# Fused attention, mixture of experts and MLP: expert items with the hidden rows turned on VectorE and carried through DRAM

**Profile.** One profiled execution on the slowest core, in us unless ns is written; L12 is line 12 of the kernel. 1 busy time (PEld: TensorE's weight loads), 2 busy tenths in 40 slices (PEclk: granted clock), 3 DMA queues, 4 the chain that ended last, 5 costly groups with the idle time before them and its releaser, 6 DMA issues.

```text
span 947.4 us, 18151 instructions
## 1 busy us (share of the span) xinstructions
PE 894.6 (94%) x6634; PEld 794.9 (84%) x6634; DVE 439.4 (46%) x742; ACT 414.3 (44%) x633; POOL 388.8 (41%) x232
## 2 busy tenths in 40 slices
PE   1879999989999999999999999999999999999996
PEld 1568988978988768889999999998988888898986
DVE  4978898998885332333333233342414141413220
ACT  5789888978773512223232222331323131313221
POOL 7557457657654345947438726800000101010101
PEclk9999999999999999999999999999999999999998
DMA  9714644553294349676276648320101102000000
GB/s 242 145 26 85 120 86 90 111 117 78 69 225 167 122 140 254 152 171 157 69 184 139 166 123 175 78 68 9 42 26 29 39 5 63 1 34 1 34 1 33
DMA packets 190872, 91.78 MB, mean 97 GB/s; under 512 B 166336, under 2 KB 183616, under 8 KB 190784
## 3 DMA queue, kind: packets, MB, share of 16 engines
q1 hardware_dynamic: 158864, 66.40, 29.9%
q10 hardware_dynamic: 28848, 14.69, 6.5%
q0 software_dynamic: 3072, 9.49, 2.6%
HBM read 71.74 MB, written 18.81 MB: 96 GB/s over the span
## 4 chain that ended last, share of the span: by engine, by line
PE 75%; ACT 7%; DVE 5%; issue 4%; POOL 4%; DMA 3%; ACTq 1%; DVEq 0%; POOLq 0%
PE psum L2058 21%; PE psum L2028 12%; PE psum L2006 11%; PE psum L2070 11%; PE psum L459 6%; PE psum L1913 3%; PE psum L1845 3%; DMA arena<-x_by_expert 3%; PE psum L1871 2%; PE psum L1863 2%; PE psum L1882 1%; PE psum L1828 1%; ACTq L1154 1%; ACT arena L893 1%; ACT L1023 1%
## 5 line engine op out<-in xcount | busy, mean ns | idle before, releaser
L2058 PE MATMUL psum<-x2t,ring 128*128 128x512 f32 x864 | 197.5, 390 | 0.7 <-DVE arena L1649 0.7
L2058 PEld LDWEIGHTS psum<-x2t,ring 128*128 128x128 f32 x864 | 162.0, 188 | 34.4 <-DVE arena L1649 1.0
L878 POOL DMA_INDIRECT out_dram<-arena x24 | 23.1, 963 | 305.2 <-ACT arena L1243 305.2
L2028 PE MATMUL psum<-ring,f_ht 128*128 x744 | 135.0, 336 | 1.7 <-DVE f_ht L1669 1.7
L2006 PE MATMUL psum<-ring,f_xt 128*128 x558 | 135.6, 397 | 1.1 <-DVE f_xt L1663 1.1
L2028 PEld LDWEIGHTS psum<-ring,f_ht 128*128 128x128 f32 x744 | 130.5, 188 | 4.8 <-issue 2.6
L459 PE MATMUL psum<-arena 128*128 128x128 f32 x760 | 103.2, 283 | 28.0 <-DVE arena L1265 19.1
L1724 DVE TENSOR_TENSOR ab_f<-psum,a_sb 128x512 f32<-128x512 f32 x48 | 33.2, 692 | 194.9 <-ACT a_sb L1233 194.9
L2006 PEld LDWEIGHTS psum<-ring,f_xt 128*128 128x128 f32 x558 | 102.7, 188 | 22.1 <-issue 1.3
L459 PEld LDWEIGHTS psum<-arena 128*128 128x128 f32 x760 | 87.8, 145 | 36.1 <-POOL arena L704 19.1
L2070 PE MATMUL psum<-wfold_half,ab 128*128 128x384 f32 x576 | 101.0, 335 | 0.0
(11 more groups left out here) (181 smaller groups left out, 1332.7 us busy)
## 6 DMA issues: line engine op xcount, KB each, us to landing
stage<-in_moe_w_dram SPq DMA_DIRECT2D x32, 384.0 KB, 7.3
stage<-in_moe_w_dram SPq DMA_DIRECT2D x8, 1536.0 KB, 8.5
y_dense<-arena ACTq DMA_DIRECT2D x31, 194.0 KB, 3.1
arena<-x_by_expert ACTq DMA_DIRECT2D x112, 48.0 KB, 2.2
arena<-in_a_re_dram SPq DMA_DIRECT2D x24, 192.0 KB, 3.8
arena<-in_a_im_dram SPq DMA_DIRECT2D x24, 192.0 KB, 3.9
arena<-in_q_dram SPq DMA_DIRECT2D x24, 192.0 KB, 3.0
arena<-in_k_dram SPq DMA_DIRECT2D x24, 192.0 KB, 3.8
```

The source lines that it names most:

```text
L2028: last = mm(psum[:, 5, 0:DM], f_ht[x][:, j, :], w2_ring[y][:, bass.ds(pr, 1), j * DM:(j + 1) * DM].rearrange("p o c -> p (o c)"), start=(j ...
L2058: last = mm(psum[:, bank, :], m_half[m][x][:, kc, j * P:(j + 1) * P], x2t[y][:, kc, :], start=(kc == 0 and x + y == 0), stop=(kc == KC - 1 ...
```

**Timings so far.**

- median of 3 runs: 948.9 us
- profiled execution: its own time: 949.5 us
- its span in the profile: 947.4 us
- TensorE matmul busy: 894.6 us (94%)
- VectorE / ScalarE / GpSimd busy: 439.4 / 414.3 / 388.8 us
- granted TensorE clock, mean: 0.99
- DMA moved: 91.78 MB, mean 97 GB/s
- chain that ended last: TensorE 75%, ScalarE 7%, VectorE 5%, DMA 3%

**Computes.**

```python
def _moe_ref(x, w_gate, w1, w2):           # x: 3072 x 384, 8 experts, F = 1024
    expert_idx = np.argmax(x @ w_gate, axis=1)
    ...                                    # gate_w: softmax value of the chosen expert
    for e in range(E):
        mask = expert_idx == e
        xe = x[mask]
        h = np.maximum(xe @ w1[e], 0.0)
        ye = h @ w2[e]
        out[mask] = gate_w[mask, None] * ye

def _moe2_ref(x, w1, w2, w3, w_out):
    a = x @ w1
    b = x @ w2
    h = a * b @ w3
    return h @ w_out

def reference(**kwargs):
    attn_out = _attn_ref(**attn_kwargs)    # gated complex linear recurrence, 4 x 8 heads x 768 x 48
    ...
    x = _moe_ref(x=x, **moe_kwargs)
    return _moe2_ref(x=x, **moe2_kwargs)
```

**Patch.** The eight TensorE transposes of an item go. VectorE turns h straight out of PSUM in 32x32 blocks (`turn_h`) into SBUF; ScalarE's queue writes it to a DRAM buffer of three slots; SyncE reads it back with the blocks exchanged between partitions (`read_h`); ScalarE's relu then moves it from SBUF into the PSUM banks that the transposes filled. `down` runs three items later than `up` (LAG = 3) instead of one. The relu therefore follows the turn. The contraction rows of the weights are numbered (p k) instead of (k p), which makes a partition's weights contiguous in DRAM. The item rows are issued by SyncE instead of ScalarE, with eight row buffers instead of six; the weights from the second expert on are issued by GpSimd in runs of 2 KB; `wfold` is loaded and split last.

```diff
+    h_d = nc.dram_tensor("h_turned", [3 * P, F], fp32).ap()
-        FR = 6
+        FR = 8
         XR = 3
+        HR, HD = 4, 3
+        hb = [cols(wh_at + i * F, F) for i in range(2)]
+        hr = [cols(wh_at + (2 + i) * F, F) for i in range(HR)]
...
+        LAG = 3
...
+            def read_h(i):                                   # SyncE
+                if i >= HR:
+                    sp.wait_ge(relu_done, 2 * (i - HR + 1))
+                sp.wait_ge(h_written[i % HD], h_writes(i))
+                for x in range(NQ):
+                    sp.dma_start(hr[i % HR][x * QP:(x + 1) * QP, :].rearrange("p (s w) -> p s w", s=NQ),
+                                 h_d[i % HD * P:(i % HD + 1) * P, x * 2 * P:(x + 1) * 2 * P].rearrange("(s f) w -> f s w", s=NQ)
+                                 ).then_inc(h_loaded[i % HD], 16)
...
-            load_expert(1)
...
-            for e in range(2, E):
-                load_expert(e)
...
+            for i in range(NS):
+                if i + XR < NS:
+                    load_rows(i + XR)                        # moved here from ScalarE's queue
+                read_h(i)
...
+            def load_next(i, e):                             # GpSimd
+                pool.wait_ge(w_split[i], 2 * e)
...
+                    src = w1[e].rearrange("(p k) f -> p (k f)", k=KC)
...
+                for half in range(2):
+                    nc.gpsimd.dma_start(runs_of((m_raw if e == E else stage)[i], half), runs_of(src, half)).then_inc(w_loaded[i], 16)
...
+            up_weights(1)
+            down_weights(1)
+            up_weights(2)
+            for e in range(2, E):
+                up_weights(e + 1)
+                down_weights(e)
+            down_weights(E)
...
             def copy_xt(i):                                  # ScalarE
                 act.wait_ge(tx_done, i + 1)
+                if i:
+                    act.wait_ge(h_done, 2 * i)
...
             def relu_h(i):
+                act.wait_ge(h_loaded[i % HD], h_reads(i))
+                rows = hr[i % HR].rearrange("p (s j t) -> p j s t", s=NQ, j=FC)
                 for half in range(2):
-                    act.wait_ge(h_done, 2 * i + half + 1)
-                    if half == 0 and later(i):
-                        act.wait_ge(th_done, 2 * i)
-                    nc.scalar.activation(f_h[:, half * BANK:(half + 1) * BANK], psum[:, 1 + half, :],
-                                         ACT.Relu).then_inc(relu_done, 1)
+                    if later(i):
+                        act.wait_ge(ht_lo, 2 * i - 1 + half)
+                    nc.scalar.activation(psum[:, 3 + half, :].rearrange("p (j s t) -> p j s t", j=4, s=NQ),
+                                         rows[:, 4 * half:4 * half + 4], ACT.Relu).then_inc(relu_done, 1)
+
+            def write_h(i):
+                if i >= HD:
+                    act.wait_ge(h_loaded[i % HD], h_reads(i - HD))
+                act.wait_ge(th_done, 2 * i + 2)
+                act.dma_start(h_d[i % HD * P:(i % HD + 1) * P, :], hb[i % 2]).then_inc(h_written[i % HD], 16)
...
+            for i in range(1, NS):                           # ScalarE's order
+                if i >= LAG:
+                    copy_ht(i - LAG)
+                if i + 1 < NS:
+                    copy_xt(i + 1)
+                write_h(i)
+                if i > LAG:
+                    store_rows(i - LAG - 1)
+                if i >= LAG - 1:
+                    relu_h(i - LAG + 1)
...
+            def turn_h(i):                                   # VectorE
+                for half in range(2):
+                    dve.wait_ge(h_done, 2 * i + half + 1)
+                    if half == 0 and i >= 2:
+                        dve.wait_ge(h_written[(i - 2) % HD], h_writes(i - 2))
+                    V.transpose(hb[i % 2][:, half * BANK:(half + 1) * BANK].rearrange("p (q j t) -> p q j t", q=2, j=FC),
+                                psum[:, 1 + half, :].rearrange("p (q f j) -> p q j f", q=2, j=FC)).then_inc(th_done, 1)
...
+            for i in range(NS):                              # VectorE's order
+                if i > LAG:
+                    copy_y(i - LAG - 1)
+                if i >= LAG:
+                    lower_ht(i - LAG)
+                turn_h(i)
+                if i + 1 < NS:
+                    lower_xt(i + 1)
                 if i + 2 < NS:
                     turn_x(i + 2)
...
                 if i:                                        # up(i), TensorE
-                    pe.wait_ge(relu_done, 2 * i)
+                    pe.wait_ge(th_done, 2 * i)
...
-            def transpose_h(i):
-                for half in range(2):
-                    pe.wait_ge(relu_done, 2 * i + half + 1)
-                    for j in range(4):
-                        jj = 4 * half + j
-                        last = tr(3 + half, j * P, f_h[:, jj * P:(jj + 1) * P])
-                    last.then_inc(th_done, 1)
...
-            up(0)
-            transpose_h(0)
-            for i in range(1, NS - 1):
-                up(i)
-                down(i - 1)
-                transpose_h(i)
-            up(NS - 1)
-            down(NS - 2)
-            transpose_h(NS - 1)
+            for i in range(NS):
+                up(i)
+                if i >= LAG:
+                    down(i - LAG)
+            for i in range(NS - LAG, NS - 1):
+                down(i)
```

More of the change, by code:

```diff
@@ L126, in bass_attention_moe_mlp @@
         beg, fill_i = [cols(take(E), E).bitcast(i32) for _ in range(2)]
+        h_beg = fill_f.bitcast(i32)
         ids = cols(take(NT), NT).bitcast(u32)
@@ L223, in bass_attention_moe_mlp @@
         f_ht = [tensor_at(f"f_ht_{y}", half_at + 2 * DM + y * F, F, fp32r).rearrange("p (j t) -> p j t", j=FC) for y in range(2)]
-        f_h = cols(take(F), F)
-        f_in = cols(take(FR * XW), FR * XW).rearrange("p (r w) -> p r w", r=FR)
+        f_in = cols(take(F + 6 * XW), F + 6 * XW)[:, 0:FR * XW].rearrange("p (r w) -> p r w", r=FR)
+        assert FR * XW <= F + 6 * XW
         align()
@@ L228, in bass_attention_moe_mlp @@
         x2 = cols(x2_at, 8 * DM).rearrange("p (b g w) -> p b g w", b=2, w=QW)
-        assert 8 * DM >= NJ * DM
-        wfold_sb = tensor_at("wfold", x2_at, NJ * DM, fp32).rearrange("p (i c) -> p i c", c=DM)
+        wfold_sb = tensor_at("wfold", stage_at, NJ * DM, fp32).rearrange("p (i c) -> p i c", c=DM)
         align()
@@ L234, in bass_attention_moe_mlp @@
         wh_at = take(2 * NJ * DM)
+        HR, HD = 4, 3
+        hb = [cols(wh_at + i * F, F) for i in range(2)]
+        hr = [cols(wh_at + (2 + i) * F, F) for i in range(HR)]
+        assert (2 + HR) * F <= 2 * NJ * DM and F == NQ * 2 * P
         xb = [cols(turn_at, DM), cols(row_sel_at, DM), cols(take(DM), DM)]
@@ L324, in bass_attention_moe_mlp @@
         fold_stored = [sem("fold_stored_0"), sem("fold_stored_1")]
-        wfold_loaded = sem("wfold_loaded")
         fill_ready = sem("fill_ready")
@@ L344, in bass_attention_moe_mlp @@
         scattered = [sem("scattered_0"), sem("scattered_1")]
-        xin_ready = [sem(f"xin_ready_{i}") for i in range(FR)]
+        xin_ready = [sem(f"xin_ready_{i}") for i in range(XR)]
+        h_written = [sem("h_written_0"), sem("h_written_1"), v_loaded[0]]
+        h_loaded = [sem(f"h_loaded_{i}") for i in range(HD)]
         tab_chain = sem("tab_chain")
@@ L367, in bass_attention_moe_mlp @@
         x2_lo = sem("x2_lo")
-        m_loaded = sem("m_loaded")
         a_done = sem("a_done")
@@ L428, in bass_attention_moe_mlp, with h_writes, h_reads, runs_of @@
         PICKED = 9
[L430 to L436, removed]
         def later(n):
             return n > 0
+        def h_writes(i):
+            return 16 * (i // HD + 1) + (16 * K * U // 2 if i % HD == 2 else 0)
+        def h_reads(i):
+            return 16 * NQ * (i // HD + 1)
+        def runs_of(t, half):
+            return t.rearrange("p (r h w) -> p r h w", h=2, w=BANK)[:, :, half]
         def x_blocks(i, x):
@@ L461, in bass_attention_moe_mlp @@
         NB = NT // 4
-        X2_ITEM = 14
+        X2_ITEM = 18
+        LAG = 3
         assert ready_item(0) < X2_ITEM and X2_ITEM + 4 < NS - 3
@@ L550, in _, with load_first_expert, load_rows @@
             load_a(2)
-            def load_expert(e):
-                if e:
-                    sp.wait_ge(w_split[0], 2 * e)
-                for x in range(NQ):
[L556 to L561, removed]
+            def load_first_expert():
+                sp.dma_start(stage[0], w1[0].rearrange("(p k) f -> p (k f)", k=KC)).then_inc(wgp_loaded, 16)
+                sp.dma_start(stage[1], w2[0].rearrange("(p j) c -> p (j c)", j=FC)).then_inc(mo_loaded, 16)
+            def load_rows(i):
+                sp.wait_ge(tx_done, i - XR + 1)
+                if i >= FR:
+                    sp.wait_ge(y_stored, 16 * (i - FR + 1))
+                row = sp.value_load(src_i[0:1, i:i + 1], min_val=0, max_val=E * CAP - P)
+                for x in range(NQ):
```

(110 more changed lines are left out.)

**Predicted.** TensorE was taken to bound the expert items: 948.9 - 24.5 for the transposes + 8 for the edges gave about 932.5 us; with 2 us for DMA bunching the forecast was 935 us, range 922 to 954 us.

**After the run.** The kernel now needs 1.1% less time.

The changed kernel takes 938.07 us (median of 4 runs, 936.44 to 939.61) against 948.87 us: a ratio of 0.9893 with a 95% interval of 0.9866 to 0.9919, some 10 us faster. The profiled execution took 936.44 us, its span is 934.5 us.

What follows compares the result with a forecast made beforehand.

Steps and rivals of the forecast that it cites:

- the transposes: TensorE, expert items: taking away the transposes' 0.79 us an item, 31 times, gains 24.5 us.
- the edges: Start and end of the expert items: waits in the first three items and at the end cost 8 us.
- the DMA: DMA beside the round trip of h: some bunching around weight loads is likely, 2 us added.
- h makes its round trip in time: Expert items: the new round trip of h has three items, some 25 us, to hide in.
- about 2 us: End of the expert items: f_ht has one buffer, so two down products in a row wait about 2 us.
- about 2 us for each of the first three items: First three items: no down product hides the chain from up's end to the next up, about 2 us each.
- The rival of the forecast: Expert items: h late during weight loads, DMA sets about 9.4 us an item, kernel 963 us; chance of slower 0.18.
- just about full: DMA, expert items: over half in use, the round trip adds 4.7 us to an 8.4 us item.

**Why the prediction came out right, and where its terms were off.**

The forecast was 935 us, made of 24.5 us for the transposes, 8 us back for the edges (fill and drain of the longer pipeline) and 2 us back for the DMA; measured were 938.07 us against 948.87 us, a ratio of 0.9893 (0.9866 to 0.9919). The direction and the mechanism were right, and each of the three terms was too small. That the sum came within some 3 us is in part luck: the gain was undersized by 3.1 us and what comes back by 7.8 us, and another 3.1 us were gained outside the stage, of which no term spoke.

**The cause of the measured gain.** TensorE sets the pace of the expert stage, and the eight transposes of an item stood on it. An undisturbed item went from 9.19 to 8.30 us. With nothing but the transposes left out of the kernel before, it took 926.63 us (ratio 0.9792); with eight dummy transposes put back into 24 items of the changed kernel, the item was 9.19 us again and the kernel took 954.06 us (ratio 1.0078). Ratios are to the kernel before as measured beside each, at 946.36 or 946.73 us.

**The term of the transposes: forecast 0.79 us an item, measured 0.89.** The forecast read the time from the start of the transposes to the start of the next up group. The groups around them became shorter too: from an up's start to its down's start it is 4.12 us without transposes ahead of it and 4.19 to 4.22 us with them. Over 31 items that makes 27.6 us, not 24.5.

**What came back: 17.8 us of these 27.6.** The expert stage (from its first up product to the second group of MLP matmuls) took 284.36 us after 294.16 us, a gain of 9.8 us. It has three stretches: the fill, up to the fifth up product; the middle, in which an up and a down product take turns; and the drain, from the last down product that follows an up. Set against groups that follow one another without a wait (4.12 us for an up, 4.19 us for a down), the changed kernel loses 8.4 us in the fill, 5.2 in the middle and 8.3 in the drain. The kernel before lost some 4 us of this kind too, 2 in its own fill and 2 in the middle, and the rest is what came back.

- The load on the DMA took 5.0 us in the middle; forecast were 2. That h makes its round trip in time was right for most of the stage, but it was the wrong thing to ask: the other transfers become slower beside the bytes of h. Between 400 and 600 us the DMA was busy 0.89 of the time (0.61 before). A fetch of rows took 5.3 us in the median, where with a quarter of h moved it took 3.6 on the same queue, and before, on ScalarE's queue, 2.1. One of 12.24 us held VectorE, which works in order, so that the lower half of h and the down product came late. With a quarter of h moved the share was 0.61, TensorE did not wait between 400 and 600 us, the middle was 5.0 us shorter, and the kernel took 928.27 us (ratio 0.9802). With a fourth buffer for the rows and an earlier issue of h's read the kernel stayed at 0.9899: that order is not the cause. Whether the sheer bytes make the fetches late or the queue that rows and h now share stays open.
- The drain lost 8.3 us, of which 5.9 went with a second buffer. Down products in a row share one f_ht buffer and waited 2.40 and 2.37 us, close to the "about 2 us" of the forecast. Not forecast was the clock: after each wait it was granted at 0.50, and 24 matmuls took 6.00 and 5.87 us instead of 4.35. With a second buffer the waits were 0.92 us, the clock stayed at 1.00, the stage took 278.30 us and the kernel 932.88 us (ratio 0.9862, by 2.9 us better than the changed kernel, where the profile shows 6.1). The Trainium skill, "TensorE: Matmul & The Clock Gate", Part 1, says that the array falls to half of its clock when it has been idle. The trace agrees with the level, 0.50; not every such wait was followed by it.
- The fill lost 8.4 us; forecast were about 2 us for each of the first three items. Until the third item is up, no down product hides the chain from up over the turn of h and the lower half of x: two waits of 1.55 us. A third of 1.72 us was ended by GpSimd's split of the next expert's weights, 0.2 us after the place that the same chain would give. Not forecast was a fourth, of 1.82 us, before the first down product: by the chain of waits h's first write to DRAM took 7.25 us, SyncE issued the read of h and a fetch of rows only behind it, and VectorE stood at these rows before it made the lower half of h. With both other losses taken away, the stage was 271.51 us and the kernel took 923.36 us (ratio 0.9753); waits of 1.55, 1.55 and 2.41 us between the first up products were nearly all that remained. The parts of the fill are read from the traces; no run took the fill itself away.

So the edges, put at 8 us, were the most undersized term: fill and drain lost 16.7 us, some 2 of which the kernel before lost too.

**The rival of the forecast**, a stage in which the DMA sets an item's pace at 9.4 us, did not come about: an undisturbed item takes 8.30 us. Its price went by the 224 GB/s that ScalarE's queue had in the kernel before with packets of some 450 bytes on the mean, but the changed kernel moved 273 GB/s from 400 to 600 us. The forecast's own "just about full" was close.

The stage gives 9.8 of the 12.9 us by which the span shrank. It began 1.3 us earlier, and the end of the kernel behind it is 1.8 us shorter (298.73 for 300.54 us). The MLP matmuls keep their pace, and these 1.8 us lie behind the last store of rows: the span ends 4.2 us after it for 6.0 us before. In the kernel with only the transposes left out, the end was 300.53 us. No run tells where these two gains come from.

**What to carry to other kernels.**

Work taken from the engine that sets the pace pays by its time from start to start, but a longer pipeline gives some of it back at each end: before lengthening a lag, see that every buffer that the last items share is doubled, since a wait of the drain may cost a second time in clock. A round trip that fits into its own lag can still cost by what it does to the small transfers beside it: price the DMA by its busy share with the new bytes in it, and look for the short fetches that an in-order engine waits for. Where two losses are suspected, take each away alone and then both, and compare stretch by stretch: here 5.0 us of the middle and 5.9 us of the drain came off each by its own edit and both together, while the totals alone would also have counted 1.5 us of clock twice.

**What the runs showed of the hardware.**

- Behind waits of 1.8 to 2.7 us of TensorE the granted clock fell at times to 0.50 for some microseconds (windows of 0.50 and 0.60 at 614 and 620 us in the changed kernel), and at times not. Groups of matmuls took 5.79 to 6.02 us behind waits of 1.82, 1.96, 2.20, 2.23, 2.37, 2.38, 2.40 and 2.67 us. Others took 4.3 to 4.4 us behind waits of 1.77, 1.82, 2.37 and 2.41 us. Behind waits of 0.92 us the clock stayed at 1.00.
- At a DMA share of 0.89, the median fetch of 48 KB of rows took 5.3 us, at 0.61 and on the same queue 3.6 us; a single one took 12.24 us.
- VectorE turned 128x512 fp32 from PSUM, read with a stride of eight elements, in 0.71 us. Its turn of 128x384 took 0.59 us with contiguous 32-element rows and 0.72 us with a stride of three.
- VectorE's transpose works in 32x32 blocks only, as the Trainium skill says in "VectorE: DVE Perf Modes", The three transpose paths. No row of the traces shows the blocks; here they were exchanged by the DRAM trip. With a quarter of that trip and a second f_ht buffer, the expert stage with VectorE's turn took 271.51 us, and 273.13 us in the kernel without any turn: the turn on VectorE did not set the pace.
